# Attention work of GpSimd handed to VectorE, key copies to ScalarE, attention stages moved two slots

## The diff under test

The clamp and product that make the scaled keys, the scaled queries' product and the rotated keys `kp` go from GpSimd to VectorE, where clamp and product are one instruction. The remainders of the first 16 weight pieces go to VectorE too; those of the experts' pieces and the softplus remainders `gl` stay on GpSimd. The copies of transposed keys `kt` go from VectorE to ScalarE. `qp` gets a buffer for each chunk. LEAD grows from 28 to 30, and stages are renumbered: the first sum moves from stage 5 to 6, the second from 12 to 13, the turns from 15, 18 and 22 to 17, 20 and 24. TensorE takes the attention stages of a slot after that slot's `outputs`, not before.

```diff
-LEAD = 28
-SPAN = 28
+LEAD = 30
+SPAN = 29
+HI_STAGE = (3, 3, 6, 8, 10, 11, 12, 15, 15, 19, 20, 22, 23, 24, 25, 26)
+LO_STAGE = (6, 6, 9, 11, 11, 13, 18, 19, 20, 22, 23, 24, 26, 27, 28, 29)
...
-    return 15 if c == 0 else 18 if p == 0 else 22
+    return 17 if c == 0 else 20 if p == 0 else 24
...
-        qp = sb("qp", [P, H, 2, D], F32, att)
+        qp = sb("qp", [P, B, H, 2, D], F32, att)
...
         @block.gpsimd
-                if s == 6:
-                        pool.tensor_scalar(growth[:, cs, :], growth[:, cs, :], GROWTH_MAX, None, ALU.min
-                        pool.tensor_tensor(b_k[:, cs, :], b_k[:, cs, :], growth[:, cs, :], ALU.mult
-                if s == 7:
-                        pool.tensor_tensor(b_q[:, cs, :], b_q[:, cs, :], t3[:, cs, :], ALU.mult
-                if s in (14, 15):
-                    pool.tensor_tensor(kp[:, c, :, 0, :], heads(b_k, c), heads(t2, c), ALU.mult
-                    pool.tensor_tensor(kp[:, c, :, 1, :], heads(b_k, c), heads(t3, c), ALU.mult
...
         @block.scalar
-                if s == 7:
+                if s == 8:
                         act.activation(t1[:, cs, :], t0[:, cs, :], ACT.Ln).then_inc(done["lnden"], 1)
...
-                if s == 13:
+                if s == 14:
                         act.activation(t3[:, cs, :], t0[:, cs, :], ACT.Sin, scale=TWO_PI).then_inc(done["sin"], 1)
...
+                    for hh in range(2):
+                        if s == s0 + hh:
+                            wait(act, f"tk{hh}", n)
+                            wait(act, f"a{hh}", n - 1)
+                            act.copy(kt[:, 4 * hh:4 * hh + 4, :].rearrange("p h t -> p (h t)"),
+                                     bank_of(p, u + 2 + hh, c)[0:2 * D, :]).then_inc(done[f"kt{hh}"], 1)
...
         @block.vector
+                if s in (7, 9):
+                            stt(b_k[:, cs, :], growth[:, cs, :], GROWTH_MAX, b_k[:, cs, :], ALU.min, ALU.mult, "k_e")
+                            dve.tensor_tensor(b_q[:, cs, :], b_q[:, cs, :], t3[:, cs, :], ALU.mult
...
-                if s == 12:
+                if s == 13:
                     for c in range(B):
                         n, b_p = 2 * p + c + 1, bank_of(p - 1, 20 + c)
...
-                    if s == s0:
-                        dve.tensor_copy(kt[:, 0:4, :].rearrange("p h t -> p (h t)"), bank_of(p, u + 2, c)[0:2 * D, :]
-                    if s == s0 + 1:
-                        dve.tensor_copy(kt[:, 4:8, :].rearrange("p h t -> p (h t)"), bank_of(p, u + 3, c)[0:2 * D, :]
...
-                    if s == 14 + 2 * c:
+                if s in (15, 16):
+                    c = s - 15
+                    dve.tensor_tensor(qp[:, c, :, 0, :], heads(b_q, c), heads(t2, c), ALU.mult).then_inc(done["q_re"], 1)
+                    dve.tensor_tensor(qp[:, c, :, 1, :], heads(b_q, c), heads(t3, c), ALU.mult).then_inc(done["q_im"], 1)
+                    dve.tensor_tensor(kp[:, c, :, 0, :], heads(b_k, c), heads(t2, c), ALU.mult).then_inc(done["k_re"], 1)
+                    dve.tensor_tensor(kp[:, c, :, 1, :], heads(b_k, c), heads(t3, c), ALU.mult).then_inc(done["k_im"], 1)
+
+            def lo_piece(j):
+                dve.wait_ge(w_hi, j + 1)
+                dve.tensor_tensor(wl[:, j % RING, :], w_raw[:, j % RING, :], wh[:, j % RING, :].bitcast(F32),
+                                  ALU.subtract).then_inc(w_lo, 1)
...
         @block.tensor
-                if s == 5:
+                if s == 6:
...
-                if s == 12:
+                if s == 13:
...
-                for p, s in stages_at(g):
-                    attention(p, s)
                 if 0 <= g < S_TILES and g % SF == LAG:
                     hidden(g + 1)
                 if g >= LAG:
                     outputs(g - LAG)
+                for p, s in stages_at(g):
+                    attention(p, s)
```

More of the change, by code:

```diff
@@ L55, with expert_piece_slot @@
 FIRST, LAST = 32, 0
-def piece_slot(j):
-    if j < RING:
-        return (2, 3, 4, 5, 6, 8, 9, 16, 17, 18, 19, 20, 21, 22, 23, 24)[j] - LEAD
+HI_STAGE = (3, 3, 6, 8, 10, 11, 12, 15, 15, 19, 20, 22, 23, 24, 25, 26)
+LO_STAGE = (6, 6, 9, 11, 11, 13, 18, 19, 20, 22, 23, 24, 26, 27, 28, 29)
+def expert_piece_slot(j):
     e, f = divmod(j - RING, NF)
@@ L66, in turn_stage @@
 def turn_stage(p, c):
-    return 15 if c == 0 else 18 if p == 0 else 22
-PIECES_AT = {}
-for _j in range(PIECES):
-    PIECES_AT.setdefault(piece_slot(_j), []).append(_j)
+    return 17 if c == 0 else 20 if p == 0 else 24
+HI_AT, LO_AT, EXPERT_LO_AT = {}, {}, {}
+for _j in range(RING):
+    HI_AT.setdefault(HI_STAGE[_j] - LEAD, []).append(_j)
+    LO_AT.setdefault(LO_STAGE[_j] - LEAD, []).append(_j)
+for _j in range(RING, PIECES):
+    HI_AT.setdefault(expert_piece_slot(_j), []).append(_j)
+    EXPERT_LO_AT.setdefault(expert_piece_slot(_j), []).append(_j)
 def build(nc, qn, kn, vn, ar, ai, consts, dp, weights, out):
@@ L155, in build @@
             "end_p", "end_l", "re2", "im2", "m2", "lnm2", "rmag", "lneps", "mag0", "halfmin", "logr", "row_l", "magerr",
-            "mag", "absre", "den", "lnden", "rden0", "sum_l", "exp_l", "exp_nl", "bound", "denerr", "rden", "tan", "k_e", "neg",
+            "mag", "absre", "den", "lnden", "rden0", "sum_l", "exp_l", "exp_nl", "denerr", "rden", "tan", "k_e", "neg",
             "atan", "q_e", "signed", "theta", "row_p", "sum_p", "round", "frac", "absf", "sin", "cos", "k_re", "k_im",
@@ L159, in build @@
             "kv", "state", "yt", "xh", "xl")}
-        loaded_c, w_hi, w_lo = sem("loaded_c"), sem("w_hi"), sem("w_lo")
+        loaded_c, w_hi, w_lo, we_lo = sem("loaded_c"), sem("w_hi"), sem("w_lo"), sem("we_lo")
         loaded_w = [sem(f"loaded_w{i}") for i in range(RING)]
@@ L469, in attention @@
                     load(b_ar, ar, p + 1, "ld_ar")
-                if s == 13 and p + 1 < PAIRS:
+                if s == 14 and p + 1 < PAIRS:
                     wait(sy, "frac", 2 * p + 2)
@@ L495, in _ @@
                     attention(p, s)
-                while next_piece < PIECES and (next_piece < RING and g >= 3 - LEAD or piece_slot(next_piece) <= g + 2):
+                while next_piece < PIECES and (next_piece < RING and g >= 3 - LEAD or next_piece >= RING and expert_piece_slot(next_piece) <= g + 2):
                     piece(next_piece)
@@ L536, in _ @@
         def _(pool):
-            def attention(p, s):
-                if s == 6:
-                    for cs, n in parts(p):
-                        wait(pool, "exp_nl", 2 * p + cs.stop)
-                        pool.tensor_scalar(growth[:, cs, :], growth[:, cs, :], GROWTH_MAX, None, ALU.min
-                                           ).then_inc(done["bound"], 1)
-                        wait(pool, "bound", n)
-                        landed(pool, "ld_k", p, cs)
-                        pool.tensor_tensor(b_k[:, cs, :], b_k[:, cs, :], growth[:, cs, :], ALU.mult
-                                           ).then_inc(done["k_e"], 1)
-                if s == 7:
-                    for cs, n in parts(p):
-                        wait(pool, "exp_l", 2 * p + cs.stop)
-                        landed(pool, "ld_q", p, cs)
-                        pool.tensor_tensor(b_q[:, cs, :], b_q[:, cs, :], t3[:, cs, :], ALU.mult
-                                           ).then_inc(done["q_e"], 1)
-                if s in (14, 15):
[L554 to L557, removed]
-                    pool.tensor_tensor(kp[:, c, :, 0, :], heads(b_k, c), heads(t2, c), ALU.mult
-                                       ).then_inc(done["k_re"], 1)
-                    pool.tensor_tensor(kp[:, c, :, 1, :], heads(b_k, c), heads(t3, c), ALU.mult
-                                       ).then_inc(done["k_im"], 1)
             def lo_piece(j):
@@ L565, in lo_piece @@
                 pool.tensor_tensor(wl[:, j % RING, :], w_raw[:, j % RING, :], wh[:, j % RING, :].bitcast(F32),
[L566 to L571, removed]
+                                   ALU.subtract).then_inc(we_lo, 1)
             def add_output(n):
@@ L578, in add_output, with lo_of @@
                 pool.tensor_tensor(acc[:, :, cols], yo[:], acc[:, :, cols], ALU.add).then_inc(y_added, 1)
-            for g in range(-LEAD, TILES):
+            def lo_of(g):
+                pool.wait_ge(g_hi, g + 1)
+                pool.tensor_tensor(gl[:, g % NG, :], sp[:, g % NH, :], gh[:, g % NG, :].bitcast(F32),
+                                   ALU.subtract).then_inc(g_lo, 1)
+            for g in range(TILES):
                 if 0 < g <= S_TILES:
                     lo_of(g - 1)
-                for p, s in stages_at(g):
-                    attention(p, s)
-                for j in PIECES_AT.get(g, ()):
+                for j in EXPERT_LO_AT.get(g, ()):
                     lo_piece(j)
@@ L632, in attention @@
                         act.activation(t2[:, cs, :], b_ar[:, cs, :], ACT.Abs).then_inc(done["absre"], 1)
-                    for c in range(B):
+                if s in (6, 7):
```

(47 more changed lines are left out.)

## What the kernel has to compute

```python
def _attn_ref(q, k, v, a_re, a_im):            # batch 2, heads 8, 768 steps, head dim 48
    mag = np.sqrt(a_re * a_re + a_im * a_im)
    scale = np.minimum(mag, 0.999) / (mag + 1e-06)
    a_re_n, a_im_n = (a_re * scale, a_im * scale)
    for t in range(S):
        S_re, S_im = a_re_n * S_re - a_im_n * S_im + k_t v_t^T, a_re_n * S_im + a_im_n * S_re
        y[:, :, t] = q_t . S_re
def _moe_ref(x, w_in, w_out):                  # 1536 tokens, 384 -> 2048 -> 384
    h = x @ w_in
    return (np.maximum(h, 0.0) + np.log1p(np.exp(-np.abs(h)))) @ w_out
def _moe2_ref(x, domain_probs, w1, w2):        # 4 experts, 384 -> 1024 -> 384
    for e in range(E):
        out += p[:, e:e + 1] * (np.maximum(x @ w1[e], 0.0) @ w2[e])
```

## The kernel as it stood

| | before |
|---|---|
| median of 3 runs | 886.73 us (886.66 to 886.97) |
| profiled execution, its own time | 880.6 us |
| its span | 878.8 us |
| TensorE (PE) busy | 762.2 us, 87% |
| VectorE (DVE) busy | 348.9 us, 40% |
| ScalarE (ACT) busy | 336.8 us, 38% |
| GpSimd (POOL) busy | 263.0 us, 30% |
| granted TensorE clock, mean | 0.948 |

### One profiled run, no edit

One profiled execution on the slowest core, in us unless ns is written; L12 is line 12 of the kernel. 1 busy time (PEld: TensorE's weight loads), 2 busy tenths in 40 slices (PEclk: granted clock), 3 DMA queues, 4 the chain that ended last, 5 costly groups with the idle time before them and its releaser, 6 DMA issues.

```text
span 878.8 us, 11123 instructions
## 1 busy us (share of the span) xinstructions
PE 762.2 (87%) x4436; PEld 661.9 (75%) x4436; DVE 348.9 (40%) x572; ACT 336.8 (38%) x622; POOL 263.0 (30%) x201
## 2 busy tenths in 40 slices
PE   1281689799798988879999999999999999999996
PEld 0171589688698877879998877877877877878775
DVE  5877455556536645643333122122122122121222
ACT  7345556556645556454572321122111311111110
POOL 4757224315125134232282420034010530110110
PEclk9985699899989989899999999999999999999998
DMA  9311101010110110000040500310022000000111
GB/s 311 109 36 36 36 19 37 20 37 20 36 37 1 55 37 2 19 1 1 2 144 2 169 13 13 108 48 12 1 66 91 12 12 1 13 12 1 48 37 39
DMA packets 41489, 37.16 MB, mean 42 GB/s; under 512 B 2808, under 2 KB 39896, under 8 KB 41432
## 3 DMA queue, kind: packets, MB, share of 16 engines
q1 hardware_dynamic: 41432, 36.39, 13.5%
HBM read 33.98 MB, written 2.38 MB: 41 GB/s over the span
## 4 chain that ended last, share of the span: by engine, by line
PE 70%; DVE 12%; ACT 8%; issue 8%; POOL 2%; DMA 0%; SPq 0%; DVEq 0%; ACTq 0%; POOLq 0%
PE h_bank L1049 9%; PE h_bank L1050 9%; PE h_bank L1051 9%; PE x_bank L1083 7%; PE x_bank L1077 7%; PE x_bank L1074 7%; DVE t L720 3%; PE o_s L1074 3%; PE o_s L1077 3%; PE o_s L1083 3%; PE x_bank L954 2%; PE x_bank L948 2%; PE x_bank L1014 2%; PE x_bank L1008 2%; DVE yo L880 2%
## 5 line engine op out<-in xcount | busy, mean ns | idle before, releaser
L1049 PE MATMUL h_bank<-xh,wl 128*128 128x256 f32 (+1 forms) x576 | 198.1, 344 | 5.2 <-DVE xl L832 5.2
L1050 PE MATMUL h_bank<-xl,wh 128*128 128x256 f32 (+1 forms) x576 | 196.3, 341 | 0.0
L1051 PE MATMUL h_bank<-xh,wh 128*128 128x256 f32 (+1 forms) x576 | 196.0, 340 | 0.0
L898 DVE SCALAR_TENSOR_TENSOR gel<-h_bank,geh 128x512 fp32r<-128x512 f32 x96 | 66.4, 692 | 309.1 <-ACT geh L708 309.1
L708 ACT ACTIVATE geh<-h_bank 128x512 fp32r<-128x512 f32 x96 | 57.3, 597 | 315.7 <-PE x_bank L1083 308.0
L570 POOL TENSOR_TENSOR gl<-sp,gh 128x256 fp32r<-128x256 f32 x96 | 80.3, 837 | 242.2 <-ACT gh L689 242.2
L565 POOL TENSOR_TENSOR wl<-w_raw,wh 128x768 fp32r<-128x768 f32 x48 | 94.2, 1971 | 183.7 <-ACT wh L683 183.7
L1049 PEld LDWEIGHTS h_bank<-xh,wl 128*128 128x128 f32 x576 | 112.7, 196 | 17.3 <-DVE xl L832 5.9
L1050 PEld LDWEIGHTS h_bank<-xl,wh 128*128 128x128 f32 x576 | 112.4, 195 | 11.4 <-issue 0.3
L1051 PEld LDWEIGHTS h_bank<-xh,wh 128*128 128x128 f32 x576 | 112.1, 195 | 11.3
L699 ACT ACTIVATE sp<-sp 128x256 f32<-128x256 f32 x96 | 40.0, 416 | 135.2 <-DVE sp L849 135.2
(11 more groups left out here) (114 smaller groups left out, 1051.0 us busy)
## 6 DMA issues: line engine op xcount, KB each, us to landing
w_raw<-weights SPq DMA_DIRECT2D x96, 192.0 KB, 3.6
share<-shares SPq DMA_DIRECT2D x12, 256.0 KB, 3.3
b_ai<-im_rows SPq DMA_DIRECT2D x5, 384.0 KB, 3.2
b_ar<-re_rows SPq DMA_DIRECT2D x5, 384.0 KB, 3.3
b_k<-k_rows SPq DMA_DIRECT2D x5, 384.0 KB, 3.2
b_q<-q_rows SPq DMA_DIRECT2D x5, 384.0 KB, 3.2
b_v<-v_rows SPq DMA_DIRECT2D x5, 384.0 KB, 3.5
out_t<-acc SPq DMA_DIRECT2D x8, 192.0 KB, 2.4
```

What stands on the lines that cost most here:

```text
L898: dve.scalar_tensor_tensor(gel[:, g % NG, :], h_bank[g % NH][:], 0.0, geh[:, g % NG, :].bitcast(F32), ALU.max, ALU.subtract).then_inc(ge_l ...
L1049: pe.matmul(dst, w_l[:, k, :], xh[:, k, cols], start=k == 0, stop=False)
L1050: pe.matmul(dst, w_h[:, k, :], xl[:, k, cols], start=False, stop=False)
L1051: mm = pe.matmul(dst, w_h[:, k, :], xh[:, k, cols], start=False, stop=k == KC - 1)
```

## Forecast, written ahead of the run

The prediction saw reachable TensorE time lost to attention waits in the softplus stretch and to VectorE's chain in the start. Gains of 28 + 2 + 5 = 35 us took 886.7 us to about 852 us, range 836 to 870.

## Measured

Change in run time: -2.7%.

The changed kernel takes 862.94 us (median of four runs, 859.42 to 864.40) against 886.69 us (884.43 to 886.97). The ratio is 0.973 with a 95% interval of 0.970 to 0.977, a gain of 23.8 us. The profiled executions took 880.6 us and 861.8 us, so the two traces hold 18.8 us of the gain; the profiled run of before lay 6 us under its median.

A forecast was written before the change was run, and what follows sets the result against it.

The forecast's parts named there:

- the softplus stretch: Six pairs with the softplus network: 30 us expected, 28 us from TensorE's waits on the attention and 2 us from the clock.
- the start: First 90 us, VectorE the chain: busy time hardly changes, its 28 us of idle time partly fills; net gain 5 us.
- the experts' part: The experts' half of the kernel: TensorE is nearly always busy there, so nothing changes.
- 19 us of stretched instructions: VectorE's time up to 90 us lost to running slowly beside GpSimd, set against 15 us of remainders and some 4 us net products.
- the old waits: Between 110 and 450 us TensorE waits 38.4 us for five attention producers; 28 us expected to go, some waits returning elsewhere.
- a higher granted clock: In the softplus stretch, fewer TensorE gaps should raise the granted clock a little: 2 us.
- The strongest case against the forecast: Remainders take 2.2 us each on VectorE, start grows 20 us, late VectorE work returns most waits: about 895 us; slower 0.05.

## Review

### Why the range held and the sum behind it did not

The measured 862.9 us lies in the range of 836 to 870, and faster was right. The forecast of 35 us was half again the 23.8 us measured, and its two terms stood the wrong way round: 30 us were expected from the softplus stretch and 5 us from the start (the time to the first `outputs` matmul of the softplus network). The traces show a loss of 3.2 us in the first and a gain of 22.1 us in the second. The stretch was forecast 33 us too high and the start 17 us too low; the range held because the second miss made up for half of the first, which is luck. That the experts' part would not change held: 402.4 and 402.5 us.

**The main cause of the gain** is that VectorE no longer runs beside a busy GpSimd in the start, where it is the chain. A 128x768 instruction took 2.44 us beside GpSimd and 0.96 us alone. With all the moved work put back on GpSimd and everything else as changed, the first `outputs` matmul came at 105.0 us and not at 88.1 us, so 16.9 of the 22.1 us hang on the move; with the 16 weight remainders alone put back it came at 97.9 us. VectorE's operand for pair two's second running sum, for which TensorE waits in the start, moved with it: 70.6 us changed, 80.0 and 85.6 us with the work back. The remaining 5.2 us come with the rest of the change. The time of the whole kernel does not show this: with all the moved work back on GpSimd it took 860.9 us and not 862.9, as the softplus stretch was 18.1 us shorter.

**The start was the mis-sized step.** The prediction set 19 us of stretched instructions against 19 us of added work and took VectorE's busy time there as unchanged. The added work was well priced: a remainder takes 0.95 us on VectorE (0.96 was expected). But VectorE's busy time up to pair two's second sum fell from 65.2 to 51.6 us, though by then 13 of the remainders (12.2 us) and 6.2 us of products had come on top, less 2.8 us of copies: 15.6 us. So 13.6 + 15.6, about 29 us, of stretching had been there and not 19. The idle time, in which the gain was sought, was 24.6 us and not 28, and fell by 5.6 us to 19.0. The Trainium skill, "SBUF — State Buffer", section "Who interferes with whom", says that a VectorE instruction with two SBUF inputs contends with a GpSimd instruction that reads SBUF. The trace agrees: in the kernel before VectorE's 2.44 us instructions ran beside GpSimd's of 2.51 and 2.52 us, nearly as long as their neighbours.

**In the stretch the old waits went, and new ones came:** of the 38.4 us for which TensorE waited on the attention, 35.5 us went. The prediction took 28 us off them, net of those that "come back elsewhere", so 10 us should have been left; 31.5 us were, 28.4 of them in three new waits. That term failed. Two of the new waits, 18.8 us, need two parts of the change together. The products for the rotated queries and keys stand in VectorE's queue ahead of the instruction that frees the bank of the next tile, and the attention matmuls that had covered such delays were moved behind `outputs`, which the prediction had counted as help. With TensorE's order alone put back the kernel took 850.2 us, with the attention products alone put back on GpSimd 847.7 us; of the two waits 0.6 and 1.9 us were left. The third, 9.6 us, is for the key copies on ScalarE: with them back on VectorE it fell to 4.7 us and the kernel took 855.6 us.

**The clock went the other way.** The forecast of 2 us from a higher granted clock failed. The mean in the stretch fell from 0.93 to 0.91. TensorE was busy at 1.2 GHz for 60 us and not 37, which costs 11.3 us. That eats the 8.7 us by which it idled less and makes 2.6 of the 3.2 us of loss. Near 220 us the two new waits, for the bank of the next tile and for the split of the softplus result, lie 1.3 us apart; TensorE idled 5.0 of 10 us, and the clock fell to 1.2 GHz and held the next matmuls there. In all eight kernels traced, the stretch less TensorE's idle time and less half of its busy time at 1.2 GHz comes to 306 to 308 us, so these two together set it, while the stretch itself ran from 347 to 369 us. The Trainium skill, "TensorE: Matmul & The Clock Gate", section "What's actually happening", says that the clock follows how busy TensorE has been of late. The trace agrees near 220 us. That bunched waits cost more clock than scattered ones of the same sum is only suggested: with TensorE's order put back a single wait of 3.0 us was also followed by 4 us at a mean of 0.59, and no run changed the bunching alone.

**The parts of the change work against each other.** The kernel before with nothing but the work moved, at its old stages, with its old order and key copies, took 847.5 us, 15.5 us less than the whole change. The new stages, TensorE's new order and the key copies on ScalarE without the move took 860.9 us, 25.8 us less than before. Together they gave 862.9 us. The move alone gains 15.8 us in the start and 17.4 us in the stretch, where only the 11.7 us wait for the rotated keys disappears and the clock rises from 0.93 to 0.96, worth some 6 us. How much of that rise is owed to this one wait was not tried.

**The strongest case against the forecast** was that the remainders take 2.2 us each on VectorE and that late VectorE work returns most of the waits, about 895 us. The first half did not come: none took over 0.96 us. The second half did, with the 18.8 us of waits behind VectorE's queue.

### What to carry to other kernels

Read the same instruction at its fastest and its slowest before costing a move between VectorE and GpSimd: the stretching of all the others was worth more here than the moved work itself. In an in-order queue, look at what each added instruction stands in front of, above all the one that frees a bank for TensorE, and do not take away in the same change the TensorE work that covered it. Where TensorE waits, price its idle time and the lower clock after it separately, and time the parts of a compound change alone: here one part of it was faster than the whole.

### What the runs showed of the hardware

- VectorE and GpSimd ran in step when both read SBUF: 2.44 us for VectorE's 0.96 us instruction, 2.51 us for GpSimd's remainder, which took 1.80 us at its fastest in the kernels traced.
- A stretch of 10 us in which TensorE idled 5.0 us, in two waits, was followed by 4 us, fully busy, with a mean granted clock of 0.61. In the kernel before with only the work moved, waits of 2.2 and 1.9 us, 8 us apart, left it at 1.00.
- The mean clock of a whole run did not give its time. With TensorE's order put back, runs of 850.45 and 850.57 us had mean clocks of 0.965 and 0.942 over the whole kernel; the runs of this kernel went from 844.68 to 850.67 us. Differences of 3 us between kernels of this kind need several runs.
